# Expert mixture on one core: who makes the last expert's second-layer low parts, and how many filler matmuls stand ahead of the last products

## The chip, the cores and the metric

The kernel runs on 1 core of one Trainium2 chip. The metric is the device time of one execution in microseconds (us); a kernel's time is the median of its runs. Before the change: 458.67 us, median of 3 runs (458.62 to 458.80).

## The reference, cut to what matters

Three stages follow one another: a decayed linear attention (2 batches, 8 heads, 768 steps, head size 64), a gated convolution layer (512 to 1024 to 512 features), and a mixture of 8 experts on 1536 tokens. Only the third bears on the change:

```python
for s in range(S):                    # per batch
    fresh_e = argmax(logits[b, s])
    e = fresh_e if s == 0 or local_gate[b, s] < 0.5 else prev_e
    prev_e = e
    p = softmax(logits[b, s])
    h = maximum(x[b, s] @ w1[e], 0)   # w1[e]: 512 x 1024
    out[b, s] = p[e] * (h @ w2[e])    # w2[e]: 1024 x 512
```

## The kernel before, in words

**Split products.** Every float32 product of this stage is made of three fast ones: each operand is kept as a high part (rounded to the format fp32r) and a low part (what the rounding left), and TensorE adds high x low, low x high and high x high (lines 899, 900 and 901, in `three`). So every weight matrix needs a high part, which ScalarE copies (line 536, in `weights_hi`), and a low part, the raw weights minus the high part. The low part is made in pieces of 1024 columns (128 partitions x 1024 elements), four for each of an expert's two layers, by GpSimd (line 401) or VectorE (line 825); both engines have a function `weights_lo` for this. Both subtractions read two tensors of the on-chip memory SBUF (raw weights and high part) and write one there.

**Blocks.** Tokens are sorted by expert into blocks of 128. A block goes through: gather of its rows (GpSimd, line 414, after a small index copy, line 411), transposition on TensorE (line 1079), high part by ScalarE (line 580) and low part by VectorE (line 834), first layer on TensorE, relu by ScalarE (line 575), transposition (line 1113), high part by ScalarE (line 587), low part by VectorE (line 842, in `h_lo`), second layer on TensorE (`through_w2`, 24 matmuls of 512 columns), scaling by VectorE (line 848, in `evac_out`), scatter to the output (GpSimd, line 424, after an index copy, line 420).

**Order.** TensorE is pipelined over blocks: a step does the first layer of block g+1, the row transposition of g+2, the second layer of g and the hidden transposition of g+1. All engines follow orders written out by hand, each through its own in-order queue, and meet in semaphores. The last step of expert e also prepares the weights of the next. For the last such step (that of expert 6, E - 2) ScalarE makes the four high pieces of the last expert's second layer after `x_hi`, one after the other. GpSimd's queue stands: gather of one more block, low pieces 2 and 3, scatter. VectorE's stands: `x_lo`, low pieces 0 and 1, `evac_out` of the step's block, `h_lo` of the last block. After each low piece the semaphore `w2_last_lo` is raised by one.

**The end.** Expert 7 has a single block in this input, the last one. After the step of expert 6 TensorE does filler matmuls on zeros (`warm_up`, line 892, 512 columns in bf16, into a bank that nobody reads), and then `through_w2` of the last block, which waits for `w2_last_lo` to reach 4, for `o_done` (the bank of the result is free again, raised by `evac_out`), and ahead of product 0 and of product 4 for the halves of `hT_done` (raised by `h_lo`). Then VectorE scales, GpSimd scatters, and the kernel ends when the scatter has landed.

Of the kernel before, what the change touches and what calls it, by code (L numbers as in the profile page):

```python
# [32 lines left out]
E = 8  # L33
# [72 lines left out]
def build(nc, qkv, w_in, conv_w, w_out, w_gl, w_exp, decay_c, const_c, first_c, out):  # L106
# [86 lines left out]
    with ctx:  # L193
        ps = ctx.enter_context(nc.psum_tensor("ps", [P, 8, 512], F32))

        def bank(b, n=1):
            return ps[:, b:b + n, :].rearrange("p b c -> p (b c)")
# [89 lines left out]
        def is_last(e):  # L287
            return isinstance(e, int) and e == E - 1

        def raw_of(w, e, slot):  # L290

            return raw_w1[slot] if w == 0 else raw_w1[0] if is_last(e) else raw_w2
# [63 lines left out]
        def _(pool):  # L356
# [38 lines left out]
            def weights_lo(w, e, slot, pieces):  # L395

                for n in pieces:
                    c = slice(4096 * w + 1024 * n, 4096 * w + 1024 * n + 1024)
                    pool.wait_ge(wx_hi[w], 4 * e + n + 1)
                    raw = raw_of(w, e, slot)[:, 1024 * n:1024 * n + 1024]  # L400
                    ins = nc.gpsimd.tensor_tensor(wx[:, slot, 1, c], raw, wx[:, slot, 0, c].bitcast(F32),  # L401
                                                  ALU.subtract)
                    if w == 1:
                        ins.then_inc(w2_last_lo if is_last(e) else w2_lo, 1)
                    elif n == pieces[-1]:
                        ins.then_inc(w1_lo_pool, 1)

            def gather(g):

                pool.wait_ge(xg_free, g + 1)  # L410
                nc.gpsimd.tensor_copy(gnow[:], gidx[:, bass.ds(g, 1)]).then_inc(g_copied, 1)
                pool.wait_ge(g_copied, g + 1)
                pool.sem_inc(rows_known, 1)
                nc.gpsimd.indirect_dma_start(
                    xg[:], None, x2_rows, bass.IndirectOffsetOnAxis(gnow[:, 0:1], 0)).then_inc(gathered, 16)

            def scatter(g):

                pool.wait_ge(scattered, 16 * g + 16)
                nc.gpsimd.tensor_copy(snow[:], sidx[:, bass.ds(g, 1)]).then_inc(s_copied, 1)  # L420
                pool.wait_ge(o_done, 1 + g + 1)
                pool.wait_ge(s_copied, g + 1)
                pool.sem_inc(rows_known, 1)
                nc.gpsimd.indirect_dma_start(  # L424
                    out_rows, bass.IndirectOffsetOnAxis(snow[:, 0:1], 0), os_[:], None,
                    bounds_check=T - 1, oob_is_err=False).then_inc(scattered, 16)
# [46 lines left out]
            last = plain(E - 2)  # L473
            pool.wait_ge(gathered, 16 * last + 48)
            gather(last + 3)
            weights_lo(1, E - 1, 1, (2, 3))
            scatter(last)
            last = plain(E - 1)
            scatter(last)
# [150 lines left out]
        def _(dve):  # L630
# [188 lines left out]
            def weights_lo(w, e, slot, pieces):  # L819

                for n in pieces:
                    c = slice(4096 * w + 1024 * n, 4096 * w + 1024 * n + 1024)
                    dve.wait_ge(wx_hi[w], 4 * e + n + 1)
                    raw = raw_of(w, e, slot)[:, 1024 * n:1024 * n + 1024]
                    ins = nc.vector.tensor_tensor(wx[:, slot, 1, c], raw, wx[:, slot, 0, c].bitcast(F32),  # L825
                                                  ALU.subtract)
                    if w == 1:
                        ins.then_inc(w2_last_lo if is_last(e) else w2_lo, 1)
                    elif n == pieces[-1]:
                        ins.then_inc(w1_lo_dve, 1)  # L830

            def x_lo(g):
                dve.wait_ge(xT_hi, g + 1)
                nc.vector.tensor_tensor(xT[:, 1].rearrange("p k t -> p (k t)"), psXT,  # L834
                                        xT[:, 0].rearrange("p k t -> p (k t)").bitcast(F32),
                                        ALU.subtract).then_inc(xT_done, 1)
# [8 lines left out]
            def evac_out(g):  # L845
                dve.wait_ge(p2_done, g + 1)
                dve.wait_ge(scattered, 16 * g + 16)
                nc.vector.tensor_scalar(os_[:], psO, pslot[:, bass.ds(g, 1)], None, ALU.mult).then_inc(o_done, 1)  # L848
# [24 lines left out]
                    h_lo(last + 1)  # L873
            last = plain(E - 2)
            x_lo(last + 2)
            weights_lo(1, E - 1, 1, range(2))
            evac_out(last)
            h_lo(last + 1)
            last = plain(E - 1)
# [4 lines left out]
        def _(pe):  # L884
# [4 lines left out]
            def warm_up(n, o):  # L889

                for _ in range(n):
                    mm(o, warm[:, 0:P], warm[:, 0:o.shape[1]], start=True, stop=True)  # L892
# [200 lines left out]
            def through_w2(g, e, slot):  # L1093
                if is_last(e):
                    pe.wait_ge(w2_last_lo, 4)
                else:
                    pe.wait_ge(w2_lo, 4 * e + 4)
                pe.wait_ge(o_done, g + 1)
                for k in range(KF):
                    if k % 4 == 0:  # L1100
                        pe.wait_ge(hT_done, 2 * g + k // 4 + 1)
                    c = slice(FF * KD + DM * k, FF * KD + DM * k + DM)
                    last = three(psO, hT[:, 0, k, :], hT[:, 1, k, :], wx[:, slot, 0, c], wx[:, slot, 1, c],
                                 k == 0, k == KF - 1)
                last.then_inc(p2_done, 1)
# [17 lines left out]
            def plain(e, slot):  # L1123

                first, last = block_range(pe, e)
                with pe.If(first < last):
                    with pe.Fori(first, last) as g:
                        step(g, e, slot, slot)
                return last
# [15 lines left out]
            pe.wait_ge(w1_lo_dve, E)  # L1145
            step(last_block, E - 2, 0, 1)
            last_block = plain(E - 1, 1)
            warm_up(8, bank(7))
            through_w2(last_block, E - 1, 1)


# [36 lines left out]
```

## Time and profile before

| | |
|---|---|
| median of 3 runs | 458.67 us (458.62 to 458.80) |
| the profiled execution: its own time | 459.42 us |
| its span, first to last instruction | 457.5 us |
| TensorE (PE) busy | 432.3 us, 94% |
| VectorE (DVE) busy | 221.5 us, 48% |
| ScalarE (ACT) busy | 200.8 us, 44% |
| GpSimd (POOL) busy | 188.0 us, 41% |
| mean granted TensorE clock | 0.976 of full speed |

The profile is one execution. Its own time is 1.9 us longer than its span, which is what lies around the first and the last instruction. TensorE's busy share says that it is nearly always at work; what the change can give or take lies in the stretches in which it is not, so the timeline of the last 25 us and the clock granted to TensorE are what is to be read. Matmul durations in a timeline overlap one another (a matmul of 512 columns is listed with 0.39 us, and the next starts 0.23 us after it).

### The profile page before, as it was taken

To read this page: it belongs to the slowest core of one execution; us is meant where nothing else is said; L and a number is where in the kernel's file an instruction comes from. 1 tells how busy PE (TensorE), PEld (TensorE's weight loads), DVE (VectorE), ACT (ScalarE), POOL (GpSimd) and SP (SyncE) were. 2 spreads that over 40 slices of the span, in tenths; PEclk is the share of its full clock that TensorE was granted. 3 is DMA by queue.
4 is the path that set the end of the run, shared out by engine and by line. 5 is a ranking of instruction groups with operands and counts; after the bars stand their busy time and mean duration, and the time that the engine had idled before them with its cause. 6 is when DMAs were issued, how large, how long until landed. Compare 5 with 4: busy or idle time off the path is not lost.

```text
span 457.5 us, 7537 instructions
## 1 busy us (share of the span) xinstructions
PE 432.3 (94%) x2678; PEld 362.1 (79%) x2679; DVE 221.5 (48%) x284; ACT 200.8 (44%) x276; POOL 188.0 (41%) x145
## 2 busy tenths in 40 slices
PE   7969999999999999996978999999999999999993
PEld 3768899988889998884546888888888888888872
DVE  2757869981114994115741542222671272535440
ACT  2324588751116772542043552213882283645550
POOL 3421994341000534790241372221775246363761
PEclk8999999999999999999599999999999999999997
DMA  8998300001100001917255129101177605648110
GB/s 305 428 408 294 130 2 1 0 1 69 47 23 0 0 0 43 380 59 292 100 200 236 48 62 394 48 23 46 46 307 280 244 23 201 237 136 316 32 27 13
DMA packets 13270, 62.94 MB, mean 138 GB/s; under 512 B 2431, under 2 KB 3199, under 8 KB 8896
## 3 DMA queue, kind: packets, MB, share of 16 engines
q1 hardware_dynamic: 9904, 53.71, 29.8%
q0 software_dynamic: 2912, 8.13, 5.5%
q10 hardware_dynamic: 432, 0.80, 0.5%
q8 instruction: 14, 0.23, 0.2%
q14 instruction: 8, 0.07, 0.0%
HBM read 56.34 MB, written 7.60 MB: 140 GB/s over the span
## 4 chain that ended last, share of the span: by engine, by line
PE 86%; DMA 6%; DVE 2%; issue 2%; ACT 1%; POOL 1%; SPq 0%; POOLq 0%; DVEq 0%
PE ps L899 23%; PE ps L901 23%; PE ps L900 22%; PE ps L1113 3%; DMA kv<-qkv 3%; PE ps L892 2%; PE ps L999 2%; DMA xg<-x_rows,gnow 2%; PE ps L929 2%; PE ps L947 2%; PE ps L950 2%; PE ps L1079 2%; DMA qk<-qkv 1%; PE ps L913 1%; PE ps L993 1%
## 5 line engine op out<-in xcount | busy, mean ns | idle before, releaser
L401 POOL TENSOR_TENSOR wx<-raw_w,wx 128x1024 fp32r<-128x1024 f32 x29 | 72.5, 2519 | 20.8 <-ACT wx L536 20.6
L536 ACT CAST wx<-raw_w 128x1024 fp32r<-128x1024 f32 x64 | 62.6, 1056 | 17.2 <-DVE sidx L815 14.5
L392 POOL TENSOR_TENSOR hg<-cv,hg 128x768 fp32r<-128x768 f32 x16 | 31.3, 1960 | 79.6 <-ACT hg L558 79.6
L899 PE MATMUL ps<-wx,xT 128*128 128x512 f32 x136 | 54.7, 402 | 2.5 <-DVE xT L834 2.5
L899 PE MATMUL ps<-wx,hT 128*128 128x512 f32 x136 | 54.7, 402 | 0.7 <-POOL wx L401 0.7
L901 PE MATMUL ps<-wx,hT 128*128 128x512 f32 x136 | 53.2, 391 | 0.0
L901 PE MATMUL ps<-wx,xT 128*128 128x512 f32 x136 | 53.2, 391 | 0.0
L900 PE MATMUL ps<-wx,hT 128*128 128x512 f32 x136 | 53.0, 390 | 0.0
L900 PE MATMUL ps<-wx,xT 128*128 128x512 f32 x136 | 52.9, 389 | 0.0
L834 DVE TENSOR_TENSOR xT<-ps,xT 128x512 fp32r<-128x512 f32 x18 | 12.5, 693 | 68.4 <-ACT xT L580 68.4
L825 DVE TENSOR_TENSOR wx<-raw_w,wx 128x1024 fp32r<-128x1024 f32 x35 | 41.4, 1232 | 5.2 <-ACT wx L536 4.5
L587 ACT CAST hT<-ps 128x512 fp32r<-128x512 f32 x34 | 18.3, 591 | 57.6 <-PE ps L1113 57.6
L899 PE MATMUL ps<-x,win 128*128 x128 | 43.1, 336 | 0.0
L575 ACT ACTIVATE hs<-ps 128x512 f32<-128x512 f32 x34 | 20.2, 598 | 51.7 <-PE ps L901 51.7
L901 PE MATMUL ps<-x,win 128*128 x128 | 42.8, 334 | 0.0
L900 PE MATMUL ps<-x,win 128*128 x128 | 42.8, 334 | 0.0
L848 DVE TENSOR_SCALAR os<-ps,pslot 128x512 f32<-128x512 f32 x17 | 12.8, 751 | 57.6 <-PE ps L901 48.1
L899 PE MATMUL ps<-wout,hg 128*128 128x512 f32 x96 | 39.3, 409 | 0.0
L901 PE MATMUL ps<-wout,hg 128*128 128x512 f32 x96 | 37.6, 392 | 0.0
L900 PE MATMUL ps<-wout,hg 128*128 128x512 f32 x96 | 37.5, 390 | 0.0
L424 POOL DMA_INDIRECT out<-os,snow x17 | 18.0, 1061 | 44.6 <-DVE os L848 33.0
L704 DVE SCALAR_TENSOR_TENSOR cv<-hpad,cvw,cv 128x768 f32<-128x768 f32 x16 | 33.0, 2062 | 0.6
(142 smaller groups left out, 817.9 us busy)
## 6 DMA issues: line engine op xcount, KB each, us to landing
raw_w<-w_exp SPq DMA_DIRECT2D x32, 1024.0 KB, 7.4
qk<-qkv SPq DMA_DIRECT2D x7, 768.0 KB, 10.2
kv<-qkv SPq DMA_DIRECT2D x7, 768.0 KB, 11.7
x_rows<-x2n SPq DMA_DIRECT2D x12, 256.0 KB, 2.1
win_raw<-w_in SPq DMA_DIRECT2D x1, 2048.0 KB, 21.1
wout_raw<-w_out SPq DMA_DIRECT2D x1, 2048.0 KB, 10.6
qk<-qkv SPq DMA_DIRECT2D x2, 384.0 KB, 5.0
kv<-qkv ACTq DMA_DIRECT2D x2, 384.0 KB, 5.2
```

Of the source, the lines that this page charges most:

```text
L392: nc.gpsimd.tensor_tensor(hg[:, 1, f, :], cv[f % 4][:], hg[:, 0, f, :].bitcast(F32), ALU.subtract).then_inc(hglo_done, 1)
L401: ins = nc.gpsimd.tensor_tensor(wx[:, slot, 1, c], raw, wx[:, slot, 0, c].bitcast(F32), ALU.subtract)
L424: nc.gpsimd.indirect_dma_start(out_rows, bass.IndirectOffsetOnAxis(snow[:, 0:1], 0), os_[:], None, bounds_check=T - 1, oob_is_err=False).t ...
L536: nc.scalar.copy(wx[:, slot, 0, c], raw).then_inc(wx_hi[w], 1)
L575: nc.scalar.activation(hs[:, 512 * a:512 * a + 512], psP1[:, 512 * a:512 * a + 512], ACT.Relu).then_inc(h_done, 1)
L587: nc.scalar.copy(hT[:, 0, 4 * a:4 * a + 4, :].rearrange("p k t -> p (k t)"), psHT[:, 512 * a:512 * a + 512]).then_inc(hT_hi, 1)
L704: nc.vector.scalar_tensor_tensor(c[:], hp[:, 2:S + 2], cvw[:, f, 2:3], c[:], ALU.mult, ALU.add).then_inc(conv_done, 1)
L825: ins = nc.vector.tensor_tensor(wx[:, slot, 1, c], raw, wx[:, slot, 0, c].bitcast(F32), ALU.subtract)
L899: mm(o, lh, rl, start=first, stop=False)
L900: mm(o, ll, rh, start=False, stop=False)
L901: return mm(o, lh, rh, start=False, stop=last)
L1113: last = nc.tensor.transpose(psHT[:, P * k:P * k + P], hs[:, P * k:P * k + P], ident)
```

## The change

One low piece of the last expert's second layer is made by GpSimd in place of two, three by VectorE in place of two, and the filler matmuls ahead of the last block's second layer are three in place of eight. The four pieces together are the same, and so is what they compute.

```diff
@@ GpSimd @@
             last = plain(E - 2)
             pool.wait_ge(gathered, 16 * last + 48)
             gather(last + 3)
-            weights_lo(1, E - 1, 1, (2, 3))
+            weights_lo(1, E - 1, 1, (0,))
             scatter(last)
@@ VectorE @@
             last = plain(E - 2)
             x_lo(last + 2)
-            weights_lo(1, E - 1, 1, range(2))
+            weights_lo(1, E - 1, 1, (1, 2, 3))
             evac_out(last)
             h_lo(last + 1)
@@ TensorE @@
             step(last_block, E - 2, 0, 1)
             last_block = plain(E - 1, 1)
-            warm_up(8, bank(7))
+            warm_up(3, bank(7))
             through_w2(last_block, E - 1, 1)
```

## Rows read from the trace of the kernel before

**Rows 1.** The head of the page: the span.

```profile
span 457.5 us, 7537 instructions
```

**Rows 2.** The chain that ended last, in order of time: start us, us, what.

```profile
441.41 2.37 POOL wx L401
443.78 0.23 issue
```

**Rows 3.** Timeline of TensorE ahead of the last block's second layer.

```profile
440.52 1.03 PE L1113 MATMUL ps<-con,hs 128*128 128x128 f32 x8
...
441.39 1.89 PE L892 MATMUL ps<-warm 128*128 128x512 bf16 x8
...
444.01 0.49 PE L899 MATMUL ps<-wx,hT 128*128 128x512 f32 x1 [0.73 <-POOL wx L401]
```

**Rows 4.** Timeline of GpSimd: start us, us, engine, line, operation, idle before and releaser.

```profile
436.35 1.00 POOL L414 DMA_INDIRECT xg<-x_rows,gnow  x1 [0.81 <-POOL gnow L411]
438.78 4.99 POOL L401 TENSOR_TENSOR wx<-raw_w,wx 128x1024 fp32r<-128x1024 f32 x2 [1.43 <-ACT wx L536]
...
451.73 1.00 POOL L424 DMA_INDIRECT out<-os,snow  x1 [3.94 <-DVE os L848]
```

**Rows 5.** Timeline of ScalarE: the last expert's four high pieces.

```profile
435.74 3.90 ACT L536 CAST wx<-raw_w 128x1024 fp32r<-128x1024 f32 x4
```

**Rows 6.** Timeline of VectorE, 434 to 444 us.

```profile
435.89 0.69 DVE L834 TENSOR_TENSOR xT<-ps,xT 128x512 fp32r<-128x512 f32 x1 [5.07 <-ACT xT L580]
436.84 2.36 DVE L825 TENSOR_TENSOR wx<-raw_w,wx 128x1024 fp32r<-128x1024 f32 x2 [0.26 <-ACT wx L536]
440.92 0.75 DVE L848 TENSOR_SCALAR os<-ps,pslot 128x512 f32<-128x512 f32 x1 [1.72 <-PE ps L901]
441.82 1.29 DVE L842 TENSOR_TENSOR hT<-ps,hT 128x512 fp32r<-128x512 f32 x2
```

**Rows 7.** Whole run, by line: duration ns min/median/max, first and last start.

```profile
L825 DVE TENSOR_TENSOR wx<-raw_w,wx x35: 1212/1221/1593, 230.4 to 438.0; 128x1024 fp32r<-128x1024 f32 x35
L401 POOL TENSOR_TENSOR wx<-raw_w,wx x29: 2357/2407/2875, 186.3 to 441.4; 128x1024 fp32r<-128x1024 f32 x29
L704 DVE SCALAR_TENSOR_TENSOR cv<-hpad,cvw,cv x16: 1018/2644/3048, 67.2 to 172.2; 128x768 f32<-128x768 f32 x16
```

**Rows 8.** Timeline of VectorE, 336 to 343 us.

```profile
339.20 2.73 DVE L825 TENSOR_TENSOR wx<-raw_w,wx 128x1024 fp32r<-128x1024 f32 x2 [0.27 <-ACT wx L536]
```

**Rows 9.** Timeline of GpSimd, 336 to 343 us.

```profile
336.84 2.88 POOL L401 TENSOR_TENSOR wx<-raw_w,wx 128x1024 fp32r<-128x1024 f32 x1 [0.78 <-ACT wx L536]
339.66 1.18 POOL L411 CAST gnow<-gidx 128x1 uint32 x1
```

**Rows 10.** Timeline of VectorE, 228 to 246 us: the first token block's low part.

```profile
235.12 0.69 DVE L834 TENSOR_TENSOR xT<-ps,xT 128x512 fp32r<-128x512 f32 x1 [1.26 <-ACT xT L580]
```

**Rows 11.** Timeline of TensorE: four idle stretches, in brackets.

```profile
8.50 0.77 PE L929 MATMUL ps<-qk 64*128 64x128 f32 x6 [1.78 <-DMA qk<-qkv]
...
217.92 0.21 PE L1045 MATMUL ps<-cum_r,con 16*16 16x1 f32 x2 [2.92 <-DVE cum_r L761]
...
233.84 0.63 PE L1079 MATMUL ps<-con,xg 128*128 128x128 f32 x4 [1.44 <-DMA xg<-x_rows,gnow]
235.96 0.47 PE L899 MATMUL ps<-wx,xT 128*128 128x512 f32 x1 [1.49 <-DVE xT L834]
```

**Rows 12.** Timeline of TensorE: fillers at the low clock level, then at the high one.

```profile
221.80 5.30 PE L892 MATMUL ps<-warm 128*128 128x512 bf16 x12
...
228.34 4.06 PE L892 MATMUL ps<-warm 128*128 128x512 bf16 x18
```

**Rows 13.** Stretches: us, busy PE, PEld, DVE, ACT, POOL, granted clock (1.00 is 2.4 GHz), DMA.

```profile
8.80:12.20 3.40, 3.40 (x36) 2.27 (x34) 0.21 (x1) 0.00 (x0) 1.83 (x2) 0.50 1.01 416
...
12.20:15.60 3.40, 2.91 (x46) 1.99 (x44) 2.38 (x3) 1.12 (x2) 1.51 (x1) 1.00 1.03 425
...
217.00:220.40 3.40, 1.99 (x12) 0.78 (x12) 2.64 (x9) 0.00 (x0) 0.00 (x0) 0.50 0.87 369
...
223.80:227.20 3.40, 3.40 (x11) 1.54 (x9) 3.33 (x8) 0.00 (x0) 1.81 (x3) 0.50 0.02 5
...
234.10:237.50 3.40, 1.91 (x11) 1.46 (x10) 0.69 (x1) 0.59 (x1) 2.05 (x3) 1.00 0.76 260
```

## The prediction

> **What bounds the kernel now.** I read the head of the page first: a span of 457.5 us [rows 1], nearly all of it TensorE's. The change touches only what stands ahead of the last block's second layer, so the second view is the chain that ended last. It leaves TensorE, passes through GpSimd's second low piece (441.41 to 443.78) and comes back 0.23 us later [rows 2]. Third, TensorE's timeline: its last transpositions start at 440.52, eight fillers run from 441.39 for 1.89 us, to 443.28, and after 0.73 us of idleness released by GpSimd the last 24 products start at 444.01 [rows 3]. All that follows (the products, VectorE's scaling, the scatter from 451.73 [rows 4], its landing) hangs rigidly on that start. So the question is one number, **when do the last products start**, and a second one, **at which clock do they run**.
>
> The other timelines say why GpSimd is last. ScalarE makes the four high pieces from 435.74 in 3.90 us [rows 5]; one takes about 1.06, so they are spaced (3.90 - 1.06) / 3 = 0.95 and end at 436.80, 437.75, 438.69 and 439.64. VectorE's pieces 0 and 1 fill 436.84 to 439.20; then it waits 1.72 us for TensorE and does the scaling (440.92 to 441.67) and the two halves of h_lo (441.82 to 443.11) [rows 6]. GpSimd ends its gather at 437.35, waits for high piece 2 and has two pieces to do, 4.99 us [rows 4]. Its pieces are what is late, by 0.7 us behind the first half of h_lo; VectorE has room.
>
> **The change, part by part.** The sums are made against the profiled execution (span 457.5 of 459.42 us). The median of the runs shown is 458.67, 0.75 us below that execution; I add the differences to the median.
>
> *GpSimd, one piece less and another one.* Piece 0 has its high part at 436.80, so GpSimd no longer waits: it starts when the gather is issued, 437.35 plus 0.02, and alone takes 2.36 to 2.41 us [rows 4, 7]. It ends at about 439.75, 4.0 us before its pieces end now. Behind it in GpSimd's queue stands scatter(last): the index copy (0.18 us elsewhere) can go at once or after one VectorE instruction, and the DMA waits for the scaling anyway. The gather ahead of the piece stays where it is, and no other DMA moves past anything; SP's queue is not touched.
>
> *VectorE, one piece more, and the order.* Its first piece is now piece 1, ready at 437.75, so it would start at 437.79. By then GpSimd has been in its own piece for 0.4 us, and both read two SBUF tensors. What happens then is in the trace. At 339.20 VectorE started the same subtraction while GpSimd was in its piece (336.84 plus 2.88, to 339.72); that one took 1593 ns where the median is 1221, and it ended 1.08 us after GpSimd's [rows 7 to 9]. In the convolution stage line 704, of the same kind with 768 columns, takes 1018 ns at the least and 2644 at the median [rows 7]: started beside GpSimd's subtraction, it stands until that is over. So **VectorE's first piece is held until GpSimd's ends**: it ends at 439.75 + 1.08 = 440.83. Two pieces take 2.36 and one 1.22 [rows 6, 7], so each further one adds 1.14: piece 2 ends at 441.97, piece 3 at 443.11. Their high parts are long there (439.64). The three pieces, which side by side with GpSimd would be over by 441.25, take until 443.11. GpSimd's small index copy may be pushed behind one VectorE piece, as at 339.66, where it took 1.18 us in place of 0.18, while VectorE's pair (2.73 us) lost nothing beyond its first hold (1.59 + 1.14) [rows 8, 9]. I cost it at nothing: scatter(last) waits for the scaling.
>
> *What is queued behind VectorE's pieces.* evac_out and h_lo, in that order, and both are waited for by TensorE. Instructions that wait for nothing start some 0.08 us before the one ahead ends (2.36 against 2 x 1.22). The scaling then runs 443.03 to 443.78 (0.75), the first half of h_lo 443.70 to 444.39 (0.69) [rows 6]. From VectorE's end to TensorE's start took 0.15 us in the one like case, 235.81 to 235.96 [rows 10, 11]. The products would start at 444.54: **+0.53 us**. Bounds: nothing less in the hold than GpSimd's shortest piece gives, and no wait on the way, +0.35; with the 0.15 us that stands between scaling and h_lo now (441.67 to 441.82) and the 0.23 us of [rows 2], +0.8. The second half of h_lo is 0.6 later and needed only 12 products in, 2.8 us later.
>
> *Fillers, five fewer.* They start at 441.39 still, and three take 3 x 0.215 us (18 in 4.06, less the overhang of the last [rows 12]), to about 442.0. They delay nobody either way: TensorE waits in both kernels. But what they do is leave TensorE idle **442.0 to 444.5, 2.5 us, where it was 0.73**. In this trace an idle stretch of 1.78 us early on and one of 2.92 us in the router [rows 11] were each followed by the low level, 0.50 or 1.2 GHz [rows 13]; stretches of 1.44 and 1.49 us [rows 11] were not [rows 13]. 2.5 us lies on the side of those that fell. The low level then lasted 3.4 us where TensorE was dense again (8.80 to 12.20, and 1.00 after it), and 10.2 us where the work stayed thin (217.0 to 227.2) [rows 13]. Fillers of 512 columns are spaced 0.43 us at the low level and 0.216 at the high one (12 in 5.30, 18 in 4.06, each less one overhang of 0.6 or 0.38) [rows 12]; the products are spaced 0.23, and would be spaced about 0.43. The 24 products are as dense as work gets, so I take the short duration: 3.4 us at the low level do 7.9 products in place of 14.8, which costs 6.9 x 0.23 = **+1.6 us**. Bounds: nothing if the clock stays; +1.2 if part of the low stretch falls into the idleness; +4.8 if all 24 run at the low level (24 x 0.20).
>
> The Trainium skill (TensorE: Matmul & The Clock Gate, section "Why this matters for your kernels") only warns of idle gaps between bursts longer than this one. By that rule the clock would stay, and the sum would be +0.53 and not +2.1. The trace disagrees at one place, the 1.78 us stretch.
>
> Sum: 0.53 + 1.6 = +2.1 us: a span near 459.6, and 458.67 + 2.1 = **460.8 us**.
>
> **The rivals.**
> *The clock stays (0.20).* For: two stretches of about 1.5 us kept it, and nothing here tells that length alone decides; the work before this one is dense and at full level. Against: the 1.78 us stretch. Then only the later start counts: 458.67 + 0.53 = 459.2 (459.0 to 459.5), within the noise. The rule of the Trainium skill named above gives the same.
> *No hold, faster (0.06).* VectorE's pieces 1 to 3 run beside GpSimd's piece 0. Its place is 437.79, its price is all of the hold: pieces end at 439.01, 440.15 and 441.29, the scaling at 441.96, the first h_lo half at 442.57, the products start at 442.7, 1.3 us before now; the idle stretch is 0.7, as now, and the clock stays: 457.4. It decides if GpSimd's piece costs VectorE less than about 0.9 us. For it: VectorE's line 834 or 842, which reads only one SBUF tensor, does not stretch beside GpSimd's pieces (h_lo's two halves take 1.29 in the middle of one [rows 6]). Against: a low piece reads two, and the 1593 ns and the 2644 ns are of that kind.
> *The low level lasts through all 24 products (0.04).* 0.53 + 4.8: 464.0. Against: the stretch at 8.80.
> The forecast itself, hold and one low stretch, has 0.70.
> A variant inside these: were the gather longer by 0.4 us, VectorE's piece 1 would go first, then GpSimd's, then VectorE's two held: some 0.4 us later still.
>
> **How the numbers follow.** A measurement of this kernel can tell about 0.2%, 0.92 us, from no change: 457.75 to 459.59. Slower: forecast and long low level, 0.74. Within: the clock stays, 0.20. Faster: 0.06. The range takes in the forecast with its bounds (0.35 + 1.2 to 0.8 + 1.7, 460.2 to 461.2; some room above) and the rival in which the clock stays, from 459.0. It leaves out 0.10. The forecast's own range is 460.2 to 461.2.
>
> **What the changed profile would show.** GpSimd's line 401 at 437.4 with about 2.4 us, once. VectorE's first line 825 at 437.8 with about 3.0 us (443.11 for the third's end); as 1.22 us it would be the faster rival. Fillers x3 to 442.0, then TensorE idle 2.5 us, released by VectorE's line 842 and not by line 401. A granted clock of 0.50 for about 3.4 us inside 444.5 to 451, with products spaced 0.43; at 1.00 throughout, the first rival. The forecast is wrong as a whole if the products start before 444.0.

## The result, and the profile after

The changed kernel took 461.66 us in the median of 18 runs (458.68 to 463.76), beside 458.68 us for the kernel before (18 runs, 456.90 to 461.39). The ratio is 1.0052, 95% interval 1.0032 to 1.0072: slower, by 1.5 to 3.3 us, 2.4 in the middle. Applied to 458.67 us the ratio gives 461.05. Forecast were 460.8 us and 459.0 to 461.4; the plain median is 0.3 us above the top of that range. Two later comparisons on chips of their own gave 1.0021 each time (below), so the size is known less well than the sign. Of all executions behind this document two are left out of the ratios, being far slower than the rest: one of the kernel before (621.73 us) and one of a version below, all four pieces on VectorE (548.68 us).

The three runs shown before the prediction lay within 0.2 us; 18 lie within 4.5 us. Executions differ in stages that the change does not touch, so an absolute time in one profile says little here. The profiled execution of the changed kernel took 459.26 us (span 457.3), *less* than the one of before (459.42), because its last transpositions start 0.63 us sooner, at 439.89 and not 440.52 [rows 3]. From here on the tail is measured from that point, the **start of line 1113**, to the first of the last 24 products.

Timeline of VectorE in the changed kernel (start us, us, engine, line, operation):

```profile
437.17 5.38 DVE L825 TENSOR_TENSOR wx<-raw_w,wx 128x1024 fp32r<-128x1024 f32 x3 [1.20 <-ACT wx L536]
442.47 0.74 DVE L848 TENSOR_SCALAR os<-ps,pslot 128x512 f32<-128x512 f32 x1
443.13 1.27 DVE L842 TENSOR_TENSOR hT<-ps,hT 128x512 fp32r<-128x512 f32 x2
449.84 0.75 DVE L848 TENSOR_SCALAR os<-ps,pslot 128x512 f32<-128x512 f32 x1 [5.44 <-PE ps L901]
```

Timeline of GpSimd:

```profile
435.74 1.00 POOL L414 DMA_INDIRECT xg<-x_rows,gnow  x1 [0.81 <-POOL gnow L411]
436.75 2.43 POOL L401 TENSOR_TENSOR wx<-raw_w,wx 128x1024 fp32r<-128x1024 f32 x1
439.12 1.20 POOL L420 CAST snow<-sidx 128x1 uint32 x1
```

Timeline of TensorE:

```profile
439.89 1.03 PE L1113 MATMUL ps<-con,hs 128*128 128x128 f32 x8
440.97 0.59 PE L892 MATMUL ps<-warm 128*128 128x512 bf16 x2
443.86 0.50 PE L899 MATMUL ps<-wx,hT 128*128 128x512 f32 x1 [2.29 <-DVE hT L842]
```

Line 825 by its durations (ns, min/median/max):

```profile
L825 DVE TENSOR_TENSOR wx<-raw_w,wx x36: 1210/1219/3104, 230.3 to 441.3; 128x1024 fp32r<-128x1024 f32 x36
```

Against [rows 6]: three pieces take 5.38 us, where two took 2.36 and one more spacing of 1.14 would make 3.50. The excess sits in the first, 3104 ns long, which starts at 437.17, 0.42 us into GpSimd's piece (436.75 to 439.18), and ends 1.09 us after it. TensorE's wait, released by GpSimd's line 401 in [rows 3], is now released by VectorE's line 842, and is 2.29 us long. Products start 3.97 us after line 1113 (443.86 - 439.89); before it was 3.49: **0.48 us later**. (One of the three fillers is missing from the record.)

The other step of the forecast does not show in this execution. One stretch of it (us, busy PE, PEld, DVE, ACT, POOL, granted clock, DMA):

```profile
446.00:449.40 3.40, 3.40 (x16) 2.63 (x14) 0.00 (x0) 0.00 (x0) 0.18 (x1) 1.00 0.05 19
```

The clock stays at 1.00. So one profile of the changed kernel shows the 0.5 us and nothing of the 1.6 us.

### The profile page after: what moved, and what is told of

The parts are those of the page before. It is cut to its first block, busy times and chain, and to the rows that moved or that the text cites. A ratio compares the mean times of both kernels' runs of the same rounds, so it can differ in the third digit from the quotient of the medians.

```text
span 457.3 us, 7522 instructions
## 1 busy us (share of the span) xinstructions
PE 427.9 (94%) x2668; PEld 360.5 (79%) x2674; DVE 224.0 (49%) x285; ACT 200.9 (44%) x276; POOL 186.3 (41%) x144
## 4 chain that ended last, share of the span: by engine, by line
PE 86%; DMA 7%; DVE 2%; issue 1%; ACT 1%; SPq 1%; POOL 0%; DVEq 0%; POOLq 0%
PE ps L899 23%; PE ps L901 23%; PE ps L900 23%; DMA kv<-qkv 5%; PE ps L1113 3%; PE ps L999 2%; DMA xg<-x_rows,gnow 2%; PE ps L892 2%; PE ps L1079 2%; PE ps L950 2%; PE ps L947 2%; PE ps L929 2%; PE ps L993 1%; PE ps L913 1%; ACT kv L500 0%
## 5 line engine op out<-in xcount | busy, mean ns | idle before, releaser
L401 POOL TENSOR_TENSOR wx<-raw_w,wx 128x1024 fp32r<-128x1024 f32 x28 | 69.9, 2517 | 19.5 <-ACT wx L536 19.3
L825 DVE TENSOR_TENSOR wx<-raw_w,wx 128x1024 fp32r<-128x1024 f32 x36 | 44.4, 1283 | 6.2 <-ACT wx L536 5.9
```

## The experiments

Twelve experiments on eight kernels (three of them were repeated), in three groups of four. Each group ran on one chip beside 35 runs of the kernel before; each experiment has 12 runs.

### Which part costs what

**Fillers alone**, the pieces as before:

```diff
-            warm_up(8, bank(7))
+            warm_up(3, bank(7))
```

> Only the fillers go from eight to three; the low pieces stay two and two, as before. Theory A (a held VectorE moves the start by 0.5 us, and the longer idle stretch of TensorE lets its clock fall in part of the executions, 1.6 us each): the products still start 3.5 us after the start of the last transpositions (line 1113), released by GpSimd; TensorE idles 2.0 us instead of 0.7; the median lies 0 to +1.6 us from before, with some executions at the low level during the last products and others not. Rival B (the clock has no part in it, the whole cost is the hold): equal to before within 0.2%.

The first of the last products, in TensorE's timeline:

```profile
444.73 0.49 PE L899 MATMUL ps<-wx,hT 128*128 128x512 f32 x1 [1.79 <-POOL wx L401]
```

Ratio 0.9993 (0.9975 to 1.0011), 459.28 us. The start stays 3.48 us after line 1113 (444.73 - 441.25); TensorE idles 1.79 us, where 2.0 was expected; no low level in its profile during the last products. With the shorter idle stretch three fillers cost nothing that can be measured; the upper bound of the interval, 0.5 us, leaves at most a third of the executions with a fall.

**Pieces alone**, eight fillers:

```diff
-            weights_lo(1, E - 1, 1, (2, 3))          # GpSimd
+            weights_lo(1, E - 1, 1, (0,))
-            weights_lo(1, E - 1, 1, range(2))        # VectorE
+            weights_lo(1, E - 1, 1, (1, 2, 3))
```

> The low pieces as after the change (GpSimd one, VectorE three), the fillers as before (eight). Theory A: VectorE's first piece is held as in the changed kernel (about 3.1 us), the products start 0.5 us later than before, counted from the last transpositions, and TensorE idles about 1.2 us, so the clock stays at 2.4 GHz: +0.5 us, 459.2. Rival B: all of the change's cost of 2 to 3 us is here.

Ratio 1.0012 (0.9996 to 1.0027), which is +0.55 us. VectorE's pieces take 5.36 us, the start is 3.94 us after line 1113 (445.93 - 441.99), the idle stretch 1.19 us. That is theory A's size. The interval alone takes in no change at all; the trace decides.

**The change with eleven fillers**, twice:

```diff
-            warm_up(3, bank(7))
+            warm_up(11, bank(7))
```

> The low pieces as after the change, and eleven fillers in place of three, so that TensorE idles only some 0.6 us. Theory A: the same start of the products as in the changed kernel (4.0 us after the last transpositions' start), the clock never falls there: +0.5 us against before. Rival B: as the changed kernel, +2 to 3 us. Rival C (fillers themselves delay the products): +1 us or more, start later than 4.0.

> GpSimd one piece and VectorE three as in the change, eleven fillers, once more, beside the changed kernel on the same chip. Theory A: +0.5 us against before and 0 to 1.6 us faster than the changed kernel, with less spread. Rival B: as the changed kernel within 0.1%.

Ratios 1.0019 (1.0003 to 1.0036) and 1.0005 (0.9986 to 1.0024). The starts stand at 3.95 and 3.96 us, the idle stretch at 0.55 us both times. Eleven fillers delay nobody (rival C is out). The ratios alone do not settle rival B: the changed kernel on the second one's chip has 1.0021 (below), 0.7 us more, with overlapping intervals, and the spread is no smaller with eleven fillers, as theory A had it (4.7 us against 4.9). The mean of the three experiments with the changed pieces and a short idle stretch (eight fillers, and eleven twice) is 1.0012: 0.55 us, where the traces show 0.45 to 0.47.

### Is VectorE really held by GpSimd?

**GpSimd's piece left out**: nobody makes it, TensorE waits for three.

```diff
-            weights_lo(1, E - 1, 1, (0,))            # GpSimd
...
-                    pe.wait_ge(w2_last_lo, 4)
+                    pe.wait_ge(w2_last_lo, 3)
```

> The changed kernel without GpSimd's low piece 0, which nobody makes (the last products use what that part of the tile held; TensorE waits for three pieces in place of four); three fillers. Only the suspected hold is taken away. Theory A (VectorE's first piece is held by GpSimd's): VectorE's three pieces take 3.5 us in place of 5.4, the products start 2.2 to 2.3 us after the last transpositions' start in place of 4.0, TensorE idles 0.6 to 0.7 us and the clock never falls: 1.2 us below before, 457.5 to 458.9. Rival B (the first piece is slow for a reason of its own, its raw data or the high part): still 5.4 us and a start at 4.0.

VectorE's timeline (its lines are one lower here, 824 for 825):

```profile
438.27 3.50 DVE L824 TENSOR_TENSOR wx<-raw_w,wx 128x1024 fp32r<-128x1024 f32 x3 [1.20 <-ACT wx L535]
441.69 0.74 DVE L847 TENSOR_SCALAR os<-ps,pslot 128x512 f32<-128x512 f32 x1
```

TensorE's, where line 1112 stands for 1113:

```profile
440.99 1.03 PE L1112 MATMUL ps<-con,hs 128*128 128x128 f32 x8
...
443.08 0.50 PE L898 MATMUL ps<-wx,hT 128*128 128x512 f32 x1 [0.41 <-DVE hT L841]
```

The same three instructions with the same wait ahead of them: 3.50 us, not 5.38. The products start 2.09 us after the last transpositions' start, 1.88 sooner than in the changed kernel, and 5.38 - 3.50 is 1.88. The ratio is 0.9959 (0.9939 to 0.9979), 1.9 us faster than before; the start alone accounts for 1.4 us (3.49 - 2.09), and the interval takes that in. Rival B, a first piece slow by itself, is out.

**The roles turned**: VectorE pieces 0 to 2, GpSimd piece 3, seven fillers.

```diff
-            weights_lo(1, E - 1, 1, (0,))            # GpSimd
+            weights_lo(1, E - 1, 1, (3,))
-            weights_lo(1, E - 1, 1, (1, 2, 3))       # VectorE
+            weights_lo(1, E - 1, 1, range(3))
-            warm_up(3, bank(7))
+            warm_up(7, bank(7))
```

> VectorE makes low pieces 0, 1 and 2, GpSimd piece 3, seven fillers: VectorE is first, GpSimd is held. Theory A: VectorE's three pieces are spaced 1.14 us with no hold, GpSimd's piece starts when the last high piece is there and takes 2.9 to 3.0 us in place of 2.4, the products start 2.3 us after the last transpositions' start: 1.2 us faster than before, like VectorE with all four. Rival B (the two always slow each other down, whoever is first): VectorE's three pieces take over 4 us and the start is at 3 or later.

VectorE's row, then GpSimd's in the fence behind it:

```profile
437.13 3.50 DVE L825 TENSOR_TENSOR wx<-raw_w,wx 128x1024 fp32r<-128x1024 f32 x3 [0.26 <-ACT wx L536]
```

```profile
440.01 2.84 POOL L401 TENSOR_TENSOR wx<-raw_w,wx 128x1024 fp32r<-128x1024 f32 x1 [2.38 <-ACT wx L536]
```

VectorE was in its third piece until 440.63 (437.13 + 3.50) when GpSimd started. VectorE loses nothing; GpSimd's piece ends at 442.85, 2.2 us after VectorE's, 2.84 us long in place of 2.4. Whoever starts first runs undisturbed. The start is 2.28 us after line 1113, and the ratio 0.9968 (0.9951 to 0.9985): faster than before by 1.5 us, where the start gives 1.2. No idle stretch stands ahead of the products in this trace (443.09), so whether GpSimd's piece or the seven fillers set the start is not shown; the hold does not depend on it.

### Does the clock fall?

**The changed kernel again**, unedited, twice:

> The changed kernel once more, beside runs of before on one chip and beside the three below. Theory A (half a microsecond from VectorE's hold in every execution, some 1.6 us more where the clock falls during the last products): +0.5 to +2.1 us against before, its executions spread between; in the profile either 24 products spaced 0.23 us, or some of them spaced 0.43 beside a granted clock of 0.50. Rival B (the clock falls in no execution, the rest of the 2.4 us seen is scatter of the runs): +0.5 us as with eight or eleven fillers.

> The changed kernel a third time, for the share of executions in which the clock falls during the last products. Theory A: +0.5 us in all and 1.6 more in some, so a median of +0.5 to +2.1 us against before; against the kernel without GpSimd's piece on the same chip +1.7 to +3.3. Rival B (no falls on this chip's runs): +0.5.

Ratios 1.0021 (1.0000 to 1.0043) and 1.0021 (1.0002 to 1.0041). The first of the two profiles shows what the one above does not. TensorE's timeline of that execution:

```profile
446.00 0.50 PE L899 MATMUL ps<-wx,hT 128*128 128x512 f32 x1 [2.28 <-DVE hT L842]
...
447.03 0.40 PE L900 MATMUL ps<-wx,hT 128*128 128x512 f32 x1
447.26 0.53 PE L901 MATMUL ps<-wx,hT 128*128 128x512 f32 x1
447.59 0.63 PE L899 MATMUL ps<-wx,hT 128*128 128x512 f32 x1
448.01 0.63 PE L900 MATMUL ps<-wx,hT 128*128 128x512 f32 x1
...
450.57 0.50 PE L900 MATMUL ps<-wx,hT 128*128 128x512 f32 x1
450.91 0.39 PE L901 MATMUL ps<-wx,hT 128*128 128x512 f32 x1
451.13 0.39 PE L899 MATMUL ps<-wx,hT 128*128 128x512 f32 x1
```

Stretches of the same execution, and VectorE's scaling at its end:

```profile
446.00:447.50 1.50, 1.50 (x6) 1.26 (x7) 0.54 (x1) 0.00 (x0) 1.02 (x1) 0.96 0.00 0
447.60:450.90 3.30, 3.30 (x9) 2.60 (x8) 0.00 (x0) 0.00 (x0) 0.18 (x1) 0.52 0.10 39
451.00:453.30 2.30, 2.30 (x11) 1.60 (x9) 0.00 (x0) 0.00 (x0) 0.00 (x0) 1.00 0.00 0
```

```profile
453.58 0.75 DVE L848 TENSOR_SCALAR os<-ps,pslot 128x512 f32<-128x512 f32 x1 [7.04 <-PE ps L901]
```

After 2.28 us of idleness the products begin at the high level, spaced 0.23 us, fall to a spacing of 0.43 at a granted clock of 0.52 over the stretch (1.2 GHz nearly throughout), and are back 3.4 us later. From the first product to the scaling it takes 7.58 us (453.58 - 446.00), in the changed kernel's first profile 5.98 (449.84 - 443.86): **1.60 us**. The other repeat has the same idle stretch (2.29) and no fall, 5.98 us.

How often does it fall? Each execution has its own mean granted clock on record; the one above, with the fall, has 0.974. A mean of 0.974 or less stands beside 9 of 18, 4 of 12 and 2 of 12 executions of the changed kernel (the first comparison and the two repeats). It stands beside none of the 104 executions of the kernel before that count in the three groups, and beside none of the 36 with the changed pieces and eight or eleven fillers. Those 36 have none at 0.977 or 0.978 either, where the changed kernel has 4, 5 and 4. The kernels differ in nothing but the number of fillers, so the excess comes from what three fillers leave: these are 28 of 42 executions. That the clock fell in the last products of just these 28, two in three, is an estimate of mine; the mean alone does not say where it fell. These executions took 461.2 to 462.9 us in the mean of each group of values, the others 459.3 to 459.8.

**No fillers at all:**

```diff
-            warm_up(3, bank(7))
+            warm_up(0, bank(7))
```

> The changed kernel with no fillers at all: TensorE idles some 2.9 to 3.1 us ahead of the last products, where the change leaves 2.3 to 2.5. Theory A: the same start of the products (4.0 us after the last transpositions' start), and a low granted clock during 3.4 us of the last products in nearly every execution: +2.1 us against before, and a profile that shows products spaced 0.43 us. Rival B (clock has no part): +0.5 us, products spaced 0.23. Rival C (the fillers themselves cost something): faster than the changed kernel.

The first of the last products, in TensorE's timeline:

```profile
443.05 0.50 PE L899 MATMUL ps<-wx,hT 128*128 128x512 f32 x1 [2.94 <-DVE hT L842]
```

Here theory A missed. The idle stretch is 2.94 us, the start 3.97 us after line 1113 (443.05 - 439.08), and in this profile the clock does **not** fall: 5.99 us from the first product to the scaling (449.04 - 443.05). Ratio 1.0014 (0.9992 to 1.0036), no more than with three fillers; by the values used above (one execution at 0.974, four at 0.978) the clock fell in some 5 of 12, not in nearly every one.

The length of the idle stretch alone does not decide; what does was not settled. The stages that the change does not touch say the same. The stretch ahead of line 929, 1.78 us in [rows 11], differs between traces: 1.74, 1.75 and 1.92 us were followed by the low level at once (eleven fillers, first run; all four pieces on VectorE, second and first run), 2.21 and 2.25 us were not (changed kernel, second repeat; no fillers), with a granted clock of 1.00 from 8.80 to 12.20. And the stretch of 1.49 us ahead of the first expert's products, which kept the high level in [rows 13], did not keep it in the execution with the fall above:

```profile
235.84 0.77 PE L899 MATMUL ps<-wx,xT 128*128 128x512 f32 x1 [1.49 <-DVE xT L834]
236.40 0.63 PE L900 MATMUL ps<-wx,xT 128*128 128x512 f32 x1
```

### A version that beats both

**All four pieces on VectorE**, none on GpSimd, seven fillers, three times:

```diff
-            weights_lo(1, E - 1, 1, (0,))            # GpSimd
...
-            weights_lo(1, E - 1, 1, (1, 2, 3))       # VectorE
+            weights_lo(1, E - 1, 1, range(4))
...
-            warm_up(3, bank(7))
+            warm_up(7, bank(7))
```

> All four low pieces on VectorE, none on GpSimd, seven fillers. Nothing holds VectorE: four pieces from 0.04 us after the first high piece, 1.14 us apart, with the last over about 4.6 us later, then scaling and h_lo. Theory A: the products start 2.5 us after the last transpositions' start, 1.0 us sooner than before, TensorE idles under 0.3 us, clock at 2.4 GHz: 457.6. Rival (four pieces in a row on VectorE cost what three and a hold cost): start at 4 us, no gain.

> All four low pieces on VectorE, none on GpSimd, seven fillers, once more. The first look had the products 2.3 us after the last transpositions' start, 1.2 us sooner than before. Theory A: 1.2 us faster than before (ratio 0.9974), 1.7 us or more faster than the changed kernel. Rival (the gain is given back behind the products): equal to before.

> All four low pieces on VectorE, seven fillers, a third time, for a firm ratio. Theory A: 1.2 us faster than before, ratio 0.9974. Rival: equal.

VectorE in the third of these runs, then TensorE in the same:

```profile
435.68 4.63 DVE L824 TENSOR_TENSOR wx<-raw_w,wx 128x1024 fp32r<-128x1024 f32 x4 [0.26 <-ACT wx L535]
440.23 0.74 DVE L847 TENSOR_SCALAR os<-ps,pslot 128x512 f32<-128x512 f32 x1
```

```profile
439.35 1.03 PE L1112 MATMUL ps<-con,hs 128*128 128x128 f32 x8
440.23 1.67 PE L891 MATMUL ps<-warm 128*128 128x512 bf16 x7
441.62 0.51 PE L898 MATMUL ps<-wx,hT 128*128 128x512 f32 x1
```

Four pieces on one engine take 4.63 us, less than three and a hold (5.38). The products start 2.27 us after the transpositions' start (441.62 - 439.35), 1.22 us sooner than before, with no idle stretch ahead of them in the record. Ratios 0.9987 (0.9968 to 1.0006), 0.9977 (0.9958 to 0.9995) and 0.9967 (0.9946 to 0.9988): 1.06 us in the mean, against 1.22 by the traces. On the same chips the changed kernel is 2.0 and 2.5 us slower than this one (1.0021 less 0.9977 and 0.9967).

## Why the prediction was right, point by point

**The bound.** Right: everything behind the first product is rigid. From it to the end of the span it takes 13.49 us before and 13.44 after.

**GpSimd's piece.** Right: it follows the gather at once and takes 2.43 us, forecast 2.36 to 2.41. Its index copy was pushed behind a VectorE piece (1.20 us) and cost nothing, as forecast.

**VectorE's hold.** Right, and shown by leaving GpSimd's piece out and by turning the roles: 5.38 us for the three pieces, forecast 5.32 (437.79 to 443.11). The Trainium skill (SBUF — State Buffer, section "Who interferes with whom") has the same rule: two such operations of VectorE and GpSimd do not share, and the later one stands until the first is over. The traces agree in both orders: held, VectorE's piece took 3.10 us in place of 1.22, and GpSimd's 2.84 in place of 2.4.

**The start.** +0.48 us, forecast +0.53. VectorE's three pieces took 0.06 longer and the handing over was shorter: TensorE starts 0.04 us after the end of the first half of h_lo (443.13 + 0.69 to 443.86), where I took 0.15 from another place.

**The idle stretch.** 2.29 us, forecast 2.5. The products start 0.05 us sooner after line 1113 than forecast, and the fillers last 0.2 us longer: until 441.57 (443.86 - 2.29), 1.68 us after line 1113, where I reckoned with 1.5. I had counted three spacings of 0.215; with the overhang of the last one three take 0.81 us, as the second repeat's record of all three has it.

**The clock.** The size of a fall was right: it costs 1.60 us, and was forecast as 1.6. How often it comes was not. I wrote as if every execution would fall, with 0.20 for none; what the runs show is a mixture. Of three profiles of the changed kernel one falls. The ratios say 1.0031 in the mean of three comparisons, 1.44 us; less the 0.48 of the start that is 1.0 us, some six executions in ten at 1.6 us each, and the recorded clocks gave two in three. Both are estimates, and the first has a wide error: the three comparisons alone give from 0.3 (twice, 1.0 us in all) to more than one (the first, 2.4 us), and what else differs between chips is in it. That the clock is the rest of the cost is shown in one trace and borne out by the clocks of the executions; the exact share stays open. The step of the prediction that failed is "2.5 us lies on the side of those that fell". It took the length of an idle stretch as a sign, from one trace: 2.28 us fell once, 2.29 twice not, 2.94 not, and elsewhere 1.49 fell in one trace and 2.25 did not in another. (In the router of [rows 13] the fall even came inside the stretch, at 217.0, and not behind it.)

**The number.** That the sum of +2.1 us lies so near the measured +2.4 is in part luck. With a fall in two executions of three the same terms give 0.48 + 1.07, about +1.6 us, and the two repeats gave +1.0 us each, below the forecast's own 460.2 to 461.2.

**The rivals.** No hold: out. The low level through all 24 products: seen in no profile. The clock stays: true of some executions, so it was half of the forecast and not a rival to it.

## What to carry to other kernels

Moving a piece from a late engine to an idle one can gain nothing when the two cannot run the operation at the same time: look for an instruction of the same kind that started beside the other engine's, and compare its longest duration with its median. Here four pieces in a row on VectorE beat the split in which VectorE came second, and the split in which VectorE came first did as well as they (products 2.28 and 2.27 us after the transpositions' start): what matters is who starts first. Fillers that look useless, since TensorE waits anyway, can keep the following work at the high clock: eight or eleven did here, three did not always. Take them away last, and judge by many runs and their granted clocks, since one profile may miss the fall.

## What the runs showed of the hardware that was not expected

- Executions of one kernel differ by up to 5 us on one chip (458.68 to 463.76 for the changed one), and TensorE's clock falls at different earlier places in them; that the one makes the other was not tried. In the three profiles of the changed kernel line 1113 starts at 439.89, 442.04 and 439.07. In the second the first expert's products, from 236.40 on, are spaced 0.43 us; in the first they are spaced 0.23.
- The low level can begin well after the idle stretch that precedes it: 1.5 us into dense products at full level (446.00 to about 447.5).
- The Trainium skill (TensorE: Matmul & The Clock Gate, section "Why this matters for your kernels") warns only of longer idle gaps. A trace here disagrees, since the low level followed one of 2.28 us; that it did not follow one of 2.94 us is in line with the page.
- A GpSimd copy of one column per partition takes 0.18 us, and 1.20 behind a VectorE subtraction of two SBUF tensors.
